# The two early slots of a mixture of experts in three fp32r passes, and the order of the expert buffers turned round

### What is the reference?

```python
logits = np.einsum('bsd,de->bse', x, w_gate)
local_gate = 1.0 / (1.0 + np.exp(-np.einsum('bsd,de->bse', x, w_local).squeeze(-1)))
for b in range(B):
    prev_e = -1
    for s in range(S):
        fresh_e = int(np.argmax(logits[b, s]))
        if s == 0 or local_gate[b, s] < 0.5:
            e = fresh_e
        else:
            e = prev_e if prev_e >= 0 else fresh_e
        prev_e = e
        p = np.exp(logits[b, s] - logits[b, s].max())
        p /= p.sum() + 1e-09
        h = np.maximum(x[b, s] @ w1[e], 0.0)
        out[b, s] = p[e] * (h @ w2[e])
```

### What does the change do?

The early expert's four weight pieces are split into parts in buffer 0 (ScalarE rounds; VectorE makes the low parts of the first two pieces, GpSimd those of the other two). Early rows and hidden values are split too, ScalarE writing the high and VectorE the low parts, and the early matmuls run three passes. Expert e's parts now lie in buffer (e + 1) % 2, so expert 0 takes buffer 1, part of which the dense network holds until its last matmul. GpSimd makes two of expert 0's low parts ahead of the gathers, and the weights of expert 1 are loaded before those of expert 2. The early outputs take banks 6 and 3, and two waits of the gathers are gone.

```diff
...
+OUT_E = 6, 3
...
-LATE = 9472 + 256 + 1024
+LATE = 9472 + 256
...
+                    if e == 2 and j < EP:
+                        sp.wait_ge(e_lo_first, j + 1)
+                    else:
+                        sp.wait_ge(e_lo[j // EP], EP * (e - 2) + j % EP + 1)
...
-            expert_piece(2, 0)
-            expert_piece(2, 1)
-            sp.wait_ge(hee_mm, 3)
-            expert_piece(1, 0)
-            sp.wait_ge(hee_mm, 4)
-            expert_piece(1, 1)
+            for j in range(2 * EP):
+                sp.wait_ge(c_hi[j // EP], j % EP + 1)
+                sp.wait_ge(c_lo[j // EP], j % EP + 1)
+                expert_piece(1, j)
             sp.wait_ge(s_xg[2], 16)
-            sp.wait_ge(yee_mm, NEARLY)
-            expert_piece(1, 2)
-            expert_piece(1, 3)
-            expert_piece(2, 2)
-            expert_piece(2, 3)
+            for j in range(2 * EP):
+                expert_piece(2, j)
...
+            def rest_c(j):
+                pool.wait_ge(c_hi[j // EP], j % EP + 1)
+                pool.tensor_tensor(e_at(0, 1, j), e_stage(0, j), e_at(0, 0, j).bitcast(F32),
+                                   ALU.subtract).then_inc(c_lo[j // EP], 1)
+
+            def rest_first(j):
+                pool.wait_ge(e_hi[0], j + 1)
+                pool.tensor_tensor(e_at(1, 1, j), e_stage(1, j), e_at(1, 0, j).bitcast(F32),
+                                   ALU.subtract).then_inc(e_lo_first, 1)
+
+            pool.wait_ge(o_mm, NT)
+            for j in range(EP, 2 * EP):
+                rest_c(j)
+            for j in range(EP):
+                rest_first(j)
...
-                elif s < NEARLY:
-                    pool.wait_ge(hee_mm, 2 * s + 2)
...
-                    b, h = e % 2, (e + 1) % 2
+                    b = (e + 1) % 2
                 else:
                     act.wait_ge(s_stage[j], e * 16)
-                    b, h = e & 1, (e + 1) & 1
-                act.activation(e_at(b, 0, j), e_stage(h, j), ACT.Copy).then_inc(e_hi[j // EP], 1)
+                    b = (e + 1) & 1
+                act.activation(e_at(b, 0, j), e_stage(b, j), ACT.Copy).then_inc(e_hi[j // EP], 1)
+
+            def round_c(j):
+                act.wait_ge(s_early[j], 16)
+                act.activation(e_at(0, 0, j), e_stage(0, j), ACT.Copy).then_inc(c_hi[j // EP], 1)
...
-            round_e(0, 0)
-            round_e(0, 1)
+            round_c(0)
+            round_c(1)
...
-                act.activation(xe[i], bk[0][:, 0:DM].rearrange("p (k t) -> p k t", k=KD),
+                act.activation(xnT_hi[:, :, i * P:(i + 1) * P], bk[0][:, 0:DM].rearrange("p (k t) -> p k t", k=KD),
                                ACT.Copy).then_inc(xeT_ready, 1)
...
             early_rows(0)
+            round_c(EP)
             early_rows(1)
             turned_x2(last, 1, bk[7])
             logits(last, 1, bk[1])
             early_hidden(0, 0)
             act.wait_ge(rt_v, RT_SHIFTED[2])
             act.activation(prob[:, T_EARLY:NT, :], shifted[:, T_EARLY:NT, :], ACT.Exp).then_inc(rt_a, 1)
+            round_c(EP + 1)
             fresh_rows(2, bk[1])
             early_hidden(0, 1)
+            act.wait_ge(o_mm, NT)
+            round_e(0, 0)
             early_turned(0)
+            round_e(0, 1)
+            early_hidden(1, 0)
             round_e(0, EP)
-            early_hidden(1, 0)
+            early_hidden(1, 1)
             round_e(0, EP + 1)
-            early_hidden(1, 1)
+            act.wait_ge(hee_mm, 2 * NEARLY)
             round_e(1, 0)
             early_turned(1)
             round_e(1, 1)
 
...
+            act.wait_ge(yee_mm, NEARLY)
             round_e(1, EP)
...
                 pe.wait_ge(s_xe[i], 16)
                 if i:
-                    pe.wait_ge(xeT_ready, i)
+                    pe.wait_ge(xeT_lo_ready, i)
...
-            def early_hidden(i, half, k):
-                if k == 0:
+            def early_hidden(i, half, step):
+                u = slice(i % 2 * P, (i % 2 + 1) * P)
+                if step == 0:
                     pe.wait_ge(xeT_ready, i + 1)
-                    pe.wait_ge(s_early[half], 16)
+                    pe.wait_ge(c_hi[0], half + 1)
                     if i:
-                        pe.wait_ge(hee_ready, half + 1)
+                        pe.wait_ge(hee_ready, 2 * i - 1 + half)
                     else:
                         pe.wait_ge(lg_ready, NT - 1 - GATED)
-                mm = pe.matmul(bk[2 + half][:], xe[i][:, k, :],
-                               stage[:, half * F1 + k * 512:half * F1 + (k + 1) * 512], start=k == 0, stop=k == KD - 1)
-                if k == KD - 1:
+                elif step == 1:
+                    pe.wait_ge(xeT_lo_ready, i + 1)
+                else:
+                    pe.wait_ge(c_lo[0], half + 1)
+                x, which = ((xnT_hi, 0), (xnT_lo, 0), (xnT_hi, 1))[step]
+                for k in range(KD):
+                    mm = pe.matmul(bk[2 + half][:], x[:, k, u], e_cols(0, which, half * F1 + k * 512, 512),
+                                   start=step == 0 and k == 0, stop=step == 2 and k == KD - 1)
+                if step == 2:
                     mm.then_inc(hee_mm, 1)
 
             def early_turn(i, half):
                 pe.wait_ge(hee_ready, 2 * i + half + 1)
                 if i:
-                    pe.wait_ge(heeT_ready, half + 1)
+                    pe.wait_ge(heeT_lo_ready, 2 * i - 1 + half)
                 else:
                     pe.wait_ge(x2_ready, NT)
                 for f in range(4):
@@ -1273,16 +1306,20 @@
                     mm = pe.transpose(bk[4 + half][:, f * P:(f + 1) * P], he[:, at:at + P], ident)
                 mm.then_inc(heeT_mm, 1)
 
-            def early_out(i, fs):
-                for f in fs:
+            def early_out(i, step):
+                x, which = ((heT_hi, 0), (heT_hi, 1), (heT_lo, 0))[step]
+                for f in range(KF2):
                     if f % 4 == 0:
-                        pe.wait_ge(heeT_ready, 2 * i + f // 4 + 1)
-                        pe.wait_ge(s_early[EP + f // 4], 16)
-                    if i and f == 0:
-                        pe.wait_ge(yoe_ready, i)
-                    mm = pe.matmul(bk[6][:, 0:DM], heT_e[:, f, :], stage[:, EP * F1 + f * DM:EP * F1 + (f + 1) * DM],
-                                   start=f == 0, stop=f == KF2 - 1)
-                if KF2 - 1 in fs:
+                        if step == 0:
+                            pe.wait_ge(heeT_ready, 2 * i + f // 4 + 1)
+                            pe.wait_ge(c_hi[1], f // 4 + 1)
+                        elif step == 1:
+                            pe.wait_ge(c_lo[1], f // 4 + 1)
+                        else:
+                            pe.wait_ge(heeT_lo_ready, 2 * i + f // 4 + 1)
+                    mm = pe.matmul(bk[OUT_E[i]][:, 0:DM], x[:, f, :], e_cols(0, which, EP * F1 + f * DM, DM),
+                                   start=step == 0 and f == 0, stop=step == 2 and f == KF2 - 1)
+                if step == 2:
                     mm.then_inc(yee_mm, 1)
...
-            for k in range(KD):
-                early_hidden(1, 1, k)
-            early_out(0, range(0, 2))
+            for step in range(3):
+                early_hidden(1, 1, step)
+            early_out(0, 0)
+            early_out(0, 1)
...
-            early_out(0, range(2, KF2))
+            early_out(0, 2)
...
             def hidden_e(s, e, half):
-                b = e if isinstance(e, int) else e & 1
+                b = (e + 1) % 2 if isinstance(e, int) else (e + 1) & 1
...
                         pe.wait_ge(heT_ready, 2 * s + half - 1)
+                    else:
+                        pe.wait_ge(heeT_lo_ready, 2 * NEARLY - 1 + half)
...
-            early_out(1, range(0, 4))
+            early_out(1, 0)
+            early_out(1, 1)
             turn_rows(0)
-            early_out(1, range(4, KF2))
+            early_out(1, 2)
...
             def rest_e(e, j):
                 dve.wait_ge(e_hi[j // EP], EP * e + j % EP + 1)
-                dve.tensor_tensor(e_at(e, 1, j), e_stage((e + 1) % 2, j), e_at(e, 0, j).bitcast(F32),
-                                  ALU.subtract).then_inc(e_lo[j // EP], 1)
+                b = (e + 1) % 2
+
+                n = EP + 1 if (e, j) == (1, 0) else 1
+                dve.tensor_tensor(e_at(b, 1, j), e_stage(b, j), e_at(b, 0, j).bitcast(F32),
+                                  ALU.subtract).then_inc(e_lo[j // EP], n)
+
+            def rest_c(j):
+                dve.wait_ge(c_hi[j // EP], j % EP + 1)
+                dve.tensor_tensor(e_at(0, 1, j), e_stage(0, j), e_at(0, 0, j).bitcast(F32),
+                                  ALU.subtract).then_inc(c_lo[j // EP], 1)
+
+            def early_rows(i):
+                dve.wait_ge(xeT_ready, i + 1)
+                u = slice(i % 2 * P, (i % 2 + 1) * P)
+                dve.tensor_tensor(xnT_lo[:, :, u], bk[0][:, 0:DM].rearrange("p (k t) -> p k t", k=KD),
```

(64 more changed lines are left out.)

### What did one profiled run look like?

The page is one execution under the profiler, slowest core; times in us unless marked ns, Lnnn a source line. Parts: engine busy times, 40 slices in busy tenths (PEclk is TensorE's granted clock), DMA queues, the critical chain, the costliest instruction groups (busy, mean ns, idle before and its releaser), DMA issues.

```text
span 382.3 us, 8854 instructions
## 1 busy us (share of the span) xinstructions
PE 370.8 (97%) x3056; PEld 338.3 (88%) x3056; DVE 283.7 (74%) x630; ACT 155.2 (41%) x281; POOL 137.6 (36%) x114
## 2 busy tenths in 40 slices
PE   8899999999999999999999999999999999999992
PEld 6799999999999999999999556899999999999981
DVE  7898898888999897889878568798536853647440
ACT  6547303213311230331441353468525852555520
POOL 2999792921760560100004007213332233223231
PEclk9999999999999999999999999999999999999998
DMA  7997903301701610500047574898975197101011
GB/s 203 326 315 216 315 22 110 116 21 34 210 2 42 179 40 24 183 3 21 22 151 243 157 286 145 295 358 287 335 259 174 45 306 275 34 22 47 23 47 42
DMA packets 32925, 56.72 MB, mean 148 GB/s; under 512 B 3293, under 2 KB 20483, under 8 KB 32752
## 3 DMA queue, kind: packets, MB, share of 16 engines
q1 hardware_dynamic: 30576, 49.84, 40.2%
q0 software_dynamic: 2304, 6.30, 5.5%
HBM read 51.41 MB, written 5.51 MB: 149 GB/s over the span
## 4 chain that ended last, share of the span: by engine, by line
PE 90%; DVE 5%; issue 1%; DMA 1%; ACT 1%; POOL 0%; SPq 0%; POOLq 0%; DVEq 0%; ACTq 0%
PE bank L1050 18%; PE bank L938 7%; PE bank L940 7%; PE bank L939 7%; PE bank L1382 5%; PE bank L1354 5%; PE bank L1390 5%; PE bank L1386 5%; PE bank L1358 5%; PE bank L1361 5%; PE bank L1371 3%; PE bank L1283 3%; PE bank L955 3%; PE bank L1260 3%; PE bank L986 2%; PE bank L976 2%
## 5 line engine op out<-in xcount | busy, mean ns | idle before, releaser
L1050 PE MATMUL bank<-xnT_hi,parts 128*128 128x256 f32 x432 | 64.9, 286 | 0.6 <-issue 0.3
L1694 DVE SCALAR_TENSOR_TENSOR stage<-stage 128x384 f32<-128x384 f32 x81 | 59.2, 778 | 0.7 <-DMA stage<-in_gate_rows 0.6
L1050 PEld LDWEIGHTS bank<-xnT_hi,parts 128*128 128x128 f32 x432 | 56.8, 191 | 1.6 <-ACT xnT_hi L727 0.5
L734 ACT ACTIVATE parts<-bank 128x512 fp32r<-128x512 f32 x36 | 21.4, 595 | 88.1 <-PE bank L1050 88.0
L668 POOL DMA_INDIRECT out_y<-late x14 | 20.5, 1462 | 93.9 <-DVE late L1982 93.9
L938 PE MATMUL bank<-parts 128*128 128x384 f32 x144 | 49.3, 342 | 0.0
L940 PE MATMUL bank<-parts 128*128 128x384 f32 x144 | 48.2, 335 | 0.0
L939 PE MATMUL bank<-parts 128*128 128x384 f32 x144 | 48.2, 334 | 0.0
L816 ACT ACTIVATE parts<-stage (+1 forms) x32 | 46.1, 1485 | 0.7 <-DMA stage<-in_w 0.7
L1951 DVE TENSOR_TENSOR parts<-stage,parts x24 | 41.1, 1755 | 4.9 <-ACT parts L816 4.2
L1050 PE MATMUL bank<-xnT_lo,parts 128*128 128x256 f32 x216 | 37.4, 283 | 0.0
(11 more groups left out here) (257 smaller groups left out, 730.4 us busy)
## 6 DMA issues: line engine op xcount, KB each, us to landing
stage<-in_w SPq DMA_DIRECT2D x36, 768.0 KB, 6.7
stage<-in_w_ch SPq DMA_DIRECT2D x6, 768.0 KB, 8.2
arena<-in_k_t SPq DMA_DIRECT2D x12, 224.0 KB, 4.8
arena<-in_r_t SPq DMA_DIRECT2D x12, 224.0 KB, 4.1
arena<-in_v_rows SPq DMA_DIRECT2D x12, 192.0 KB, 4.5
arena<-in_k_rows SPq DMA_DIRECT2D x12, 192.0 KB, 3.7
x_rows<-stage SPq DMA_DIRECT2D x12, 192.0 KB, 1.9
arena<-in_r_rows SPq DMA_DIRECT2D x10, 192.0 KB, 3.9
```

The lines of the kernel that those rows point to most:

```text
L734: act.activation(hT_hi[:, 2 * q:2 * q + 2, :].rearrange("p a t -> p (a t)"), bk[6 + q % 2][:], ACT.Relu).then_inc(h_hi_ready, 1)
L1050: mm = pe.matmul(acc, w[:, k, at], x[:, k, :], start=start and k == 0, stop=stop and k == KD - 1, skip_group_check=first and q == 0)
L1694: dve.scalar_tensor_tensor(spent[n % NSPENT], x2[t % 2], 1.0, wgr[e], ALU.mult, ALU.mult, accum_out=lg[:, t, e:e + 1]).then_inc(s_spent, 1)
```

### What were the times without the change?

| measure | before |
| --- | --- |
| time, median of 3 | 384.45 us (383.56 to 384.80) |
| span of the profiled execution | 382.3 us |
| TensorE (PE) busy | 370.8 us, 97% |
| VectorE (DVE) busy | 283.7 us, 74% |
| ScalarE (ACT) busy | 155.2 us, 41% |
| GpSimd (POOL) busy | 137.6 us, 36% |
| TensorE's share of the chain that ended last | 90% |
| PE / DVE / ACT / POOL busy in 212 to 222 us | 9.68 / 4.56 / 4.33 / 0.00 us |
| the same in 222 to 231 us | 9.00 / 6.75 / 4.56 / 0.15 us |
| the same in 231 to 240 us | 8.75 / 8.14 / 2.95 / 7.04 us |
| granted TensorE clock, 200 to 340 us | 1.00 |

### What was predicted before the run?

TensorE, almost never idle from 212 to 240 us, was taken as the bound: 4.3 us saved, 1.7 lost in waits, later slots unchanged, so 384.45 - 2.6 = 381.8 us, range 379.6 to 384.3.

### Faster or slower?

The edit cost 3.1% of the run time.

The changed kernel took 397.36 us (median of 6, 392.80 to 400.09) beside 383.81 us for the kernel before (382.12 to 384.80): a ratio of 1.031, 95% interval 1.026 to 1.036. By this ratio it is slower by about 12 us.

A forecast was written before the change was run, and what follows sets the result against it.

The forecast's parts named there:

- four low parts of 1536 columns beside VectorE: GpSimd takes four low parts at 3.49 us each, 14 us in all, just ahead of the gathers.
- done without a break, from 212 to about 227 us: GpSimd's four low parts fill 14 us from 212 to about 227 us, before the gathers.
- the slower side: Late gathers behind GpSimd's low parts, contended with VectorE, and VectorE's later work hold up slot 0: 6 us, 386.2 us; slower 0.12.
- late gathers: Part of the slower outcome: gathers start late behind GpSimd's low parts, contended with VectorE; within 6 us in all.
- 4.3 us saved on the early products: TensorE, 212 to 240 us: twelve 512-column products save about 2.6 us, sixteen 384-column products about 1.7 us.
- its own rows: TensorE timings: three 512-column products 2.77 us plain, 2.10 in three passes; 384-column products 0.66 against 0.55 us each.
- 1.7 us of it lost in waits: Of TensorE's 4.3 us saving, 1.7 us is expected not to reach the end because of waits.
- VectorE's later low parts pressing on TensorE from 245 to 250 us: VectorE's last low parts push its probabilities table and expert 0's last low part towards TensorE's need near 245 to 250 us.

### Why was the prediction wrong?

The forecast was 381.8 us, 2.6 us faster than the 384.45 us known then; the changed kernel is 3.1% slower than the kernel before, about 12 us. The early slots are two slots of rows that fill TensorE's time while VectorE works out the routing; the main slots follow. A low part is a weight piece minus its rounded high part.

**The main cause: GpSimd's four low parts hold VectorE.** The forecast let GpSimd make four low parts of 1536 columns beside VectorE and asked only whether they are done before the gathers. Their durations were right, 3.43 to 3.53 us each. The step that failed is that they run at no cost to VectorE. Four VectorE operations on the routing chain, each with both inputs in SBUF, took 3.31, 2.60, 3.19 and 4.09 us instead of 0.16, 0.47, 0.15 and 1.00: 11.4 us, all on the chain that ended last. With GpSimd's operations cut from 1536 to 8 columns the kernel took 383.38 us, ratio 0.9989 to before instead of 1.031, which is 0.032 of 383.8, or 12.3 us. With memsets in their place, which write to the same places and read nothing, these four VectorE operations were short and the kernel took 386.11 us. With four GpSimd subtractions added to the kernel before, it took 392.71 us beside 383.75. With VectorE making the low parts itself, four times 1.75 us, it took 386.05 us. The Trainium skill, "SBUF — State Buffer", section "Who interferes with whom", states that a VectorE instruction with two SBUF inputs contends with a GpSimd instruction that reads SBUF; the traces agree, with 3.19 us in place of 0.15 for the subtraction of one column.

**GpSimd's time.** The forecast had the four low parts done without a break, from 212 to about 227 us. They ran from 212.40 to 237.02 us: GpSimd waited 7.42 and 3.40 us between them for high parts that ScalarE rounds. With memsets in their place, where GpSimd also waited 2.98 us for ScalarE, the last ended at 226.34 us. That speaks for the hold itself as the main reason of the spread, as ScalarE's work hangs on TensorE's, but no run takes it apart. The spread mattered: it put the fourth operation beside a fourth step of the routing.

**The way to the slower side was named and mis-told.** The forecast had contention with VectorE in its sentence on a slower outcome, but as late gathers, with 6 us in all for this and for the first main slot. The gathers were not held up by GpSimd: it stood idle for 11.00 us before the first of them, waiting for VectorE. The held operations come before the gathers, in the routing that GpSimd itself needs.

**TensorE's saving.** The forecast was 4.3 us saved on the early products (its own rows give 2.7 + 1.7 = 4.4) with 1.7 us of it lost in waits, 2.6 us in all. With GpSimd's operations tiny, the first main slot starts 24.63 us after the last dense matmul where it was 27.28: 2.65 us. Three passes over eight products of 384 columns took 4.43 us, 0.55 per product as forecast. That 2.65 meets the forecast's 2.6 is luck: the forecast meant the whole kernel, and all of the 1.7 us for waits was gone (4.3 - 2.65) before the first main slot began.

**The first main slot.** The forecast saw VectorE's later low parts pressing on TensorE from 245 to 250 us, and put that, with all other waits, at 1.7 us. It was under-sized. Ahead of the low half of the hidden values there now stand two low parts of weight pieces instead of one, 3.42 us instead of 1.75. In the changed kernel TensorE waits 2.05 us for it and the slot takes 16.77 us instead of 14.71, 2.1 us more, at full clock. With tiny GpSimd operations TensorE waits 2.04 us, then runs two groups at a partly lowered clock, 1.99 and 2.76 us instead of 1.55 each: 3.5 us in that slot, which eat the 2.65 us. With one of the two moved behind the slot's output, on top of tiny GpSimd operations, the wait was 0.38 us and the kernel took 381.11 us, ratio 0.994 (0.9913 to 0.9967).

**The sum.** In the profiled execution the span grew from 382.3 to 398.3 us, by 16.0. Up to the first main slot it is 14.25 us (41.53 instead of 27.28), and 2.1 us in that slot. The 14.25 us are made up of the saving, -2.65, of 11.4 us of held VectorE operations, and of a rest of 5.5 us, which is an estimate by difference (41.53 less 24.63 + 11.4). TensorE had stood still from 213.01 to 216.55 us, among other waits, and matmuls behind such waits ran at 1.2 GHz: the granted clock was 0.50 from 231 to 240 us, and nine matmuls of 512 columns took 4.14 us in place of 2.27. With dummy matmuls in three of its waits the clock stayed at 1.00 up to the first main slot, which started after 35.62 us, yet the time showed no gain (395.33 us, ratio 1.0342); there only three operations were held, by 8.8 us, and still 2.2 us of rest were left over 24.63 + 8.8. So the rest need not be the clock's alone. For the 12 us of the ratio, -2.65 + 11.4 + 2.1 makes 10.8 us, if the held operations last as long in the executions that were not profiled; no trace shows that, and what the clock costs in them stays open.

### What carries over to other kernels?

Before work goes from VectorE to GpSimd, look at which VectorE operations will be under way then: a tiny one with two SBUF inputs can last as long as GpSimd's whole instruction, so long GpSimd operations belong where VectorE reads PSUM or nothing waits for it. A busy share of 0.00 for GpSimd in a stretch does not mean that work put there is free, least of all beside a chain of short dependent operations. When early work is made cheaper, follow the order of the engine that feeds the next stage as well: with GpSimd out of the way, a single low part of 1.7 us too early gave back what the early slots had gained.

### What was not expected of the hardware?

- GpSimd's hold lasts until its instruction ends, and one VectorE operation gets through between two: with four GpSimd subtractions of 1536 columns in a row, 2.7 us each, three VectorE operations of 0.17 us took 2.41, 2.67 and 2.67 us.
- It depends on where the inputs lie. A scan with one input in PSUM took its 0.47 us beside a running GpSimd subtraction, the next scan with both in SBUF took 2.60 us.
- In the one case where VectorE began first it kept its pace: an operation that began 0.43 us ahead of GpSimd's took 1.01 us, and GpSimd's 3.88 instead of 3.45.
- A GpSimd memset, which reads nothing, left operations with two SBUF inputs alone (0.15 and 1.00 us) but held three that take one tensor and scalars: 0.95, 1.41 and 1.33 us instead of 0.22, 0.17 and 0.17. The Trainium skill, "VectorE: DVE Perf Modes", section "Mode 2×_2P — use both read ports for one tensor", says that single-source operations of this kind, with input and output in SBUF, can use both read ports for their one tensor; the durations agree with that.
- The same wait for TensorE was followed by a lower clock in some kernels and not in others. With tiny GpSimd operations the granted clock was still 1.00 in the first microsecond after a wait of 2.04 us and then fell to 0.50 for some two microseconds: sixteen matmuls lost 1.6 us beside the wait itself. With memsets it fell as well after 2.05 us, and with dummy matmuls after 2.04 us. In the changed kernel a wait of 2.05 us, and with VectorE making the low parts one of 2.37 us, left the clock at 1.00. Each is one execution.
